# Clustered attention and two MLPs: a third of the value products moved from block 0 to block 1

### Which function is being tuned?

```
# attention, for each of B*H = 16 heads, S = 768, D = 64
q_assign = argmax(normed(q) @ normed(centroids).T)     # 16 clusters
k_assign = argmax(normed(k) @ normed(centroids).T)
scores = where(q_assign == k_assign, q @ k.T / sqrt(D), -1e9)
attn = softmax(scores)
x = attn @ v                                            # to 1536 tokens x 512
# first MLP: softplus
x = softplus(x @ w_in) @ w_out                          # 512 -> 2048 -> 512
# second MLP: rational function P/Q of the hidden values
h = x @ w_in2
out = (P(h) / (Q(h) + 1e-6)) @ w_out2
```

### Which lines change?

In block 0 the value products are left out; block 1 makes the second and the last third one after the other. In block 0 only the cluster products stand between the two tiles' transposes, and the transposes of the cluster scores come after the second tile's.

```
             if ahead and i == 0 and not first:
                 cluster_scores(g + 1)
-            if not (first and i < VFIRST):
-                third = (i - VFIRST) % BLOCKS
-                values(g if i >= VFIRST else g - 1, third // 3, third % 3, ahead)
-            if ahead and i == 0 and not first:
-                turn_scores(g + 1)
+            if i > 0 and not (first and i < VFIRST):
+                for third in (1, 2) if i == 1 else ((i - VFIRST) % BLOCKS,):
+                    values(g if i >= VFIRST else g - 1, third // 3, third % 3, ahead)
             if ahead and i == 3:
                 turn_clusters(g + 1)
             if not scoring and i < 2:
                 early_product(2 * i + 1)
             if not (first and two < 0) and (scoring or two < 0):
                 turn(g, two)
+            if ahead and i == 0 and not first:
+                turn_scores(g + 1)
```

### Where does the old version spend its time?

How to read it: one execution, slowest core, us unless ns; L and a number is a source line. 1 busy time by engine, 2 the same in 40 slices (tenths; PEclk the granted TensorE clock), 3 DMA queues, 4 the chain that set the end, 5 groups by cost and what they waited for, 6 DMA issues and landing times.

```text
span 773.9 us, 11785 instructions
## 1 busy us (share of the span) xinstructions
PE 758.8 (98%) x3776; PEld 594.3 (77%) x3776; DVE 516.7 (67%) x880; ACT 459.7 (59%) x826; POOL 261.4 (34%) x271
## 2 busy tenths in 40 slices
PE   5899999999999999999999999999999999999997
PEld 3777677777766888888888888888888888888886
DVE  6888888898765533343334444698777877787775
ACT  4888887888865232333233323376666666666663
POOL 2655655555554930000001444442222222222222
PEclk9999999999999999999999999999999999999999
DMA  8756746755511310000000223200000100010001
GB/s 214 189 124 165 192 107 161 190 145 128 137 43 65 111 39 1 1 1 0 1 0 27 95 95 95 82 15 0 1 1 0 55 1 0 1 54 0 0 0 54
DMA packets 24401, 50.17 MB, mean 65 GB/s; under 512 B 3920, under 2 KB 5968, under 8 KB 24368
## 3 DMA queue, kind: packets, MB, share of 16 engines
q1 hardware_dynamic: 24368, 49.76, 24.2%
HBM read 26.25 MB, written 3.15 MB: 38 GB/s over the span
## 4 chain that ended last, share of the span: by engine, by line
PE 96%; DVE 3%; DMA 1%; ACT 0%; issue 0%; SPq 0%; DVEq 0%
PE bank_s L1170 34%; PE bank_o L1077 17%; PE bank_t L1077 17%; PE bank_o L1050 9%; PE bank_t L1032 8%; PE bank_s L1008 8%; DVE neg_max L751 1%; PE bank_o L984 1%; DMA raw_k<-in_kT 1%; PE bank_o L1001 0%; PE bank_s L1077 0%; DVE probsT L771 0%; DVE q_lo L720 0%; PE bank_o L992 0%; DVE stage L943 0%
## 5 line engine op out<-in xcount | busy, mean ns | idle before, releaser
L459 POOL TENSOR_TENSOR g_lo<-el_q,g_hi 128x512 fp32r<-128x512 f32 x48 | 62.5, 1303 | 198.9 <-ACT g_hi L653 198.9
L393 POOL TENSOR_SCALAR probs<-probs,row_inv 128x768 f32<-128x768 f32 x96 | 85.9, 908 | 85.1 <-DVE row_inv L764 85.1
L520 ACT ACTIVATE probs<-bank_s,neg_max 128x768 f32<-128x768 f32 x96 | 85.8, 899 | 5.3 <-DVE neg_max L751 5.0
L751 DVE TENSOR_REDUCE neg_max<-bank_s 128x1 f32<-128x768 f32 x96 | 87.3, 950 | 0.5 <-PE bank_s L1008 0.5
L1032 PEld LDWEIGHTS bank_t<-ident,probs 128*128 128x128 f32 x576 | 66.1, 141 | 24.6 <-POOL probs L393 13.0
L1032 PE MATMUL bank_t<-ident,probs 128*128 128x128 f32 x576 | 82.2, 278 | 2.0 <-DVE probsT L771 1.3
L439 POOL TENSOR_TENSOR win_lo<-stage,win_hi 128x512 fp32r<-128x512 f32 x16 | 21.1, 1322 | 184.4 <-DVE win_hi L875 184.4
L1008 PE MATMUL bank_s<-k_op,q_op 80*128 80x384 f32 (+1 forms) x384 | 81.0, 353 | 1.9 <-ACT probs L520 1.4
L1170 PE MATMUL bank_s<-g_hi,wout_lo 128*128 128x512 f32 x192 | 76.1, 396 | 0.0
L1077 PE MATMUL bank_o<-x_hi,win_lo 128*128 (+1 forms) x192 | 75.7, 394 | 0.0
L1170 PE MATMUL bank_s<-g_lo,wout_hi 128*128 128x512 f32 x192 | 75.6, 394 | 0.0
(11 more groups left out here) (133 smaller groups left out, 1481.5 us busy)
## 6 DMA issues: line engine op xcount, KB each, us to landing
stage<-in_w SPq DMA_DIRECT2D x32, 256.0 KB, 2.7
stage<-in_m SPq DMA_DIRECT2D x32, 256.0 KB, 2.6
k_op<-k_hi SPq DMA_DIRECT2D x32, 192.0 KB, 3.2
q_op<-q_hi SPq DMA_DIRECT2D x16, 384.0 KB, 4.5
k_op<-k_lo SPq DMA_DIRECT2D x16, 192.0 KB, 4.9
q_op<-q_lo SPq DMA_DIRECT2D x16, 192.0 KB, 5.0
v_sb<-in_v SPq DMA_DIRECT2D x16, 192.0 KB, 2.4
out<-stage SPq DMA_DIRECT2D x12, 256.0 KB, 2.2
```

The lines of the kernel that those rows point to most:

```text
L393: pool.tensor_scalar(probs[:, t % 4], probs[:, t % 4], row_inv[:, t % 4:t % 4 + 1], 1.0, ALU.mult, ALU.mult).then_inc(normed, 1)
L459: pool.tensor_tensor(g_lo[:, f % NG], el_q[:, f % 4], g_hi[:, f % NG].bitcast(F32), ALU.subtract).then_inc(r_ready, 1)
L520: act.activation(probs[:, t % 4].rearrange("p (i n) -> p i n", i=2), bank_s[:, 2 * (t % 2):2 * (t % 2) + 2, 0:HALF], ACT.Exp, bias=neg_max ...
L751: dve.tensor_reduce(neg_max[:, t % 4:t % 4 + 1], bank_s[:, 2 * (t % 2):2 * (t % 2) + 2, 0:HALF], mybir.AxisListType.XY, ALU.max, negate=Tr ...
```

### How long did it take before?

| | before |
|---|---|
| median of 3 runs | 776.57 us (775.85 to 776.65) |
| the profiled execution | 775.97 us, span 773.9 us |
| TensorE matmul, busy | 758.8 us (98%) |
| VectorE, busy | 516.7 us (67%) |
| ScalarE, busy | 459.7 us (59%) |
| GpSimd, busy | 261.4 us (34%) |
| chain that ended last, TensorE | 96% of the span |

### What was predicted before the run?

TensorE, busy throughout attention, was taken to bound the kernel. Losses of 1.5 us in six looped pairs and 1.1 us in the last sum to 2.6, less a little 2.4 us: 779.0 us, range 776.9 to 781.0.

### Faster or slower?

Change in run time: +0.32%.

The changed kernel took 778.58 us (median of 8 runs, 778.36 to 779.73) against 776.61 us for the kernel before: the ratio is 1.0032, 95% interval 1.0022 to 1.0042, or 1.7 to 3.3 us slower.

The account below looks back on a forecast made before the run.

Parts of the forecast that it names:

- Each looped pair loses about 0.25 us to waits in block 0: Block 0 of six looped pairs: late second transposes and cluster-score transposes, net of the saved switch, cost 0.25 us each, 1.5 us.
- Block 1's own waits have slack: Block 1, which grows by the moved value products (1.44 us): its own waits were taken to have slack, with no loss counted.
- saved switch between forms: Merging the two thirds of value products in block 1 saves one switch between forms, under 0.1 us.
- The last pair loses 1.1 us: Last pair, without cluster products: second transposes could start near 94.5 but wait until about 95.6, losing 1.1 us.
- The strongest way to no slowdown: GpSimd's and VectorE's tiles ready by 95.3, only last pair loses, switches return 0.6 us: 777.0 us; within 0.2% chance 0.27.

### Why was the prediction right?

The forecast was 779.0 us, in the range 776.9 to 781.0, slower by 2.4 us; measured were 778.58 us and 1.7 to 3.3 us slower. The main cause is the one that it named: TensorE had no idle time to win back in attention, its work stays the same, and without the 1.44 us of value products in block 0 it reaches work whose operands are not ready: in the trace of the changed kernel it waits 0.93 us for GpSimd in the last pair, 0.84 us behind it, and some 0.2 us in block 0 of each looped pair. With these products put back into block 0 of the last pair and the blocks behind it, the kernel took 777.62 us, 1.4 us over the one before in place of 2.5; the rest lies in the six looped pairs, 0.21 us each. That the total fits so closely is partly luck, since one term was missing and two were too large.

- *Each looped pair loses about 0.25 us to waits in block 0.* The size was right: 27.61 us for a pair in place of 27.40. Block 0 took 4.24 us, where 5.44 less the 1.44 that left make 4.00; block 1 took 0.04 us more than 4.31 and 1.44, and block 2 gave back 0.07. The weight of the causes in block 0 was not right. The forecast put 0.2 to 0.3 us on GpSimd's late scaling and VectorE's copy, and 0.1 us on ScalarE's copy of the cluster scores. The scaling did make the transposes of block 0's second tile 0.21 us late, but with GpSimd scaling before it splits the weight piece, pairs still took 27.61 us: the transposes of the cluster scores then waited 0.23 us for ScalarE's copy, which ends at the same time whatever GpSimd does. Two delays that lead to the same moment cost only once, and taking one away gives nothing.
- *Block 1's own waits have slack.* This step failed. The copy of block 0's second tile stands behind two steps of the cluster search on VectorE, and half of block 1's transposes waited 0.21 us for it. In a kernel with the change in the looped pairs alone, GpSimd scaling first and VectorE's copy of block 0's first tile moved forward, a pair took 27.61 to 27.63 us; with the second tile's copy also ahead of the search, 27.47 us, 0.14 less. The forecast gave no row for the slack. The wait cost little net, since block 1 also has the saved switch between forms (below).
- *The last pair loses 1.1 us.* TensorE waited 0.93 us there for GpSimd, and 0.82 us were lost up to block 2: 1.00 in block 0, of which block 1 with its merged thirds gave back 0.18. Here other engines stand right behind too: with GpSimd scaling first, half of the second tile's transposes waited 0.34 us for ScalarE's copy out of `bank_t` and the other half 0.16 us for VectorE's, and 0.60 us stayed lost.
- *Nothing was put down for the blocks behind the last pair.* This is the term that the sum missed: TensorE waited 0.84 us there for the same late scaling, and 0.65 us were lost. The first hidden products of the MLP stand between the two transposes as a filler, 0.8 us of them, but the second tile is not scaled by then. With GpSimd scaling before it splits the weight piece this stretch took 29.24 us, less than the 29.66 of the kernel before. The 0.3 us too much for the last pair, and some 0.2 us too much in the loop, made up for most of what was missed.
- *The saved switch between forms (from the shape of the transposes to that of the value products and back) gives under 0.1 us.* This term was too small: 16 value products in a row took 2.73 us to the next start, where twice eight take 2 x 1.44 = 2.88. The Trainium skill, "TensorEngine Tiling (Array Packing)", section "Key Properties", says that a change of tiling mode drains TensorE. The trace agrees that the switch costs, with 0.15 us for one pair of switches saved.
- *The strongest way to no slowdown: GpSimd's and VectorE's tiles are ready in time, only the last pair loses, and the saved switches give back 0.6 us.* GpSimd's tile was not ready: at all three places (in the loop, in the last pair and behind it) TensorE's row names it as the releaser. That its order is not the whole answer is shown by the 777.40 us (ratio 1.0019) of the changed kernel with GpSimd scaling first.

GpSimd's tile is late since the split of a weight piece, 1.28 us long, stands before it in program order and itself waits 2.34 us for ScalarE. The Trainium skill, "PSUM — Partial Sum Buffer", section "Engine vs sequencer instructions", says that the queues of ScalarE, VectorE and GpSimd are strictly first in, first out. The trace agrees: the scaling began at 95.64 us in the changed kernel, where the split ended at 95.66, though its own input (`row_inv`) had been ready 1.2 us before, at 94.46.

What stays open: with the last pair as before, GpSimd scaling first and two VectorE copies moved forward, a pair takes 27.47 us, still 0.07 over the kernel before. Its block 0 takes 4.23 us, 0.23 over the 4.00 without waits; blocks 1 and 2 give back 0.09 and 0.08. In block 0 the trace shows TensorE's weight loads waiting 0.25 us for ScalarE's copy of the cluster scores, but no run took this wait away alone. Moving the transposes of the cluster scores behind block 1's scores exposed a wait of 0.36 us for the exponentials, at 27.79 us a pair.

### What carries over to other kernels?

When TensorE is busy all the time, moving a product from one place to another removes nothing; look at what the product was covering. List, for the next two operations of the engine, when each operand is finished by every other engine, in that engine's own program order, and do so at each place where the same code runs with other neighbours (in the loop, in its last round and behind it). Where two operands are ready at nearly the same time, making one of them earlier can give nothing, as GpSimd's did in the loop here.

### What was not expected?

- The same edit that lost time in the loop gains behind the last pair once GpSimd scales first: 29.24 us against 29.66. Of this, 0.15 us lie in the two value thirds in a row, and 0.17 us in one step fewer from transposes to value products: six transposes take 0.74 to 0.75 us up to value products and 0.57 to 0.58 us up to the MLP's first products.
- In the kernel with VectorE's copies moved, one looped pair of five took 27.88 us in place of 27.47, and in it ScalarE waited 2.13 us for a transfer. In the same pair of the other changed kernels this wait was 0.77 to 1.70 us, and their pairs were all alike; in the kernel before there was none. This is one pair, and no run moved the transfer, so that it can set a pair's time is likely and not shown.
